# Attention's product with V: plain float32 with masked probabilities stationary, in place of split parts with V stationary

## The edit

The product with V is made with the masked probabilities as they are, in float32: for each of the five blocks of 128 query rows of a tile, a block of `probs` (128 keys x 128 queries) is the stationary operand and V's 65 columns (`v_rows`, float32) stream. The result has queries on the partitions, so that no turn through `o_t` is needed; VectorE scales it from `o_acc` right behind the last product of the head. `probs_hi`, `probs_lo`, `v_hi`, `v_lo`, `o_t`, and what made them, are gone. `probs` is padded with zero columns from 576 to 640. `o_acc` keeps its two banks, now one for each of two heads in turn. The product stays three tiles behind. V is loaded straight to `v_rows`, in an order of its own in DRAM, at other points of the schedule.

```diff
-        v_nat = sb("v_nat", [P, 2, 2, NT, D])
+        sb("behind_raw", [P, 4 * NT * D])
...
-        probs = sb("probs", [P, 4, S])
-        probs_hi = sb("probs_hi", [P, 4, S], F32R)
-        probs_lo = sb("probs_lo", [P, 4, S], F32R)
-        v_hi = sb("v_hi", [P, 2, NT, D + 2], F32R)
-        v_lo = sb("v_lo", [P, 2, NT, D + 2], F32R)
-        o_t = sb("o_t", [P, 2, SP])
+        probs = sb("probs", [P, 4, SP])
+        v_rows = sb("v_rows", [P, U, NT, D + 2])
...
# SyncE: loads of V
-                wait(sp, v_split, h0 - U + 2)
-                sp.dma_start(v_nat[:, pair, :, :, :].rearrange("p g t d -> p g (t d)"),
-                             vh[h0:h0 + 2].rearrange("h p n -> p h n")).then_inc(v_in[pair], 16)
+                wait(sp, pv_done, (h0 - U + 2) * NT)
+                sp.dma_start(v_rows[:, 2 * pair:2 * pair + 2, :, 0:D].rearrange("p g t d -> p (g t) d"),
+                             vh[h0 // 2].rearrange("p (t d) -> p t d", d=D)).then_inc(v_in[pair], 16)
...
# TensorE: the product
-                    wait(pe, lo_done, tile(i, m) + 1)
+                    wait(pe, freed, past("st", i, m))
                     if t == 0:
-                        wait(pe, v_split, head(i, h) + 1)
-                        wait(pe, ot_out, head(i, h))
-                    if t == FULL:
-                        wait(pe, v_tail_done, head(i, h) + 1)
-                    products = ((v_hi, probs_hi), (v_lo, probs_hi), (v_hi, probs_lo)) if t < FULL else ((v_lo, probs_hi), (v_lo, probs_lo))
-                    for a in range(2):
-                        half = slice(a * HALF, a * HALF + HALF)
-                        o = o_acc[0:D + 1, a, 0:HALF]
-                        for n, (values, weights) in enumerate(products):
-                            mm = pe.matmul(o, values[:, h % 2, t, 0:D + 1], weights[:, m % 4, half], start=(t == 0 and n == 0),
-                                           stop=(t == FULL and n == 1))
+                        wait(pe, v_in[h % U // 2], (head(i, h - h % U) // U + 1) * 16)
+                        wait(pe, o_scaled, head(i, h) - 1)
+                    for b in range(NT):
+                        mm = pe.matmul(o_acc[:, h % 2, b * (D + 2):b * (D + 2) + D + 1], probs[:, m % 4, b * P:b * P + P],
+                                       v_rows[:, h % U, t, 0:D + 1], start=(t == 0 and b == 0), stop=(t == FULL), skip_group_check=True)
                     mm.then_inc(pv_done, 1)
...
-                if f is not None and has(i, f - 2, NH, U):
-                    h = f - 2
-                    wait(pe, ot_out, head(i, h) + 1)
-                    for t in range(NT):
-                        mm = pe.transpose(ring[:, place("om", i, f), 0, t * (D + 2):t * (D + 2) + D + 1],
-                                          o_t[0:D + 1, h % 2, t * P:t * P + P], ident[0:D + 1, 0:D + 1])
-                    mm.then_inc(o_turned, 1)
...
# ScalarE
-                        wait(act, lo_done, tile(i, c) - 3)
+                        wait(act, pv_done, tile(i, c) - 3)
...
-                        act.activation(probs_hi[:, m % 4, :], probs[:, m % 4, :], ACT.Copy).then_inc(hi_done, 1)
...
-                    act.activation(v_hi[:, lane, :, 0:D], v_nat[:, pair, lane, :, :], ACT.Copy).then_inc(v_hi_done, 1)
...
-                    act.activation(o_t[0:D + 1, h % 2, 0:S].rearrange("p (a n) -> p a n", a=2), o_acc[0:D + 1, :, 0:HALF],
-                                   ACT.Copy).then_inc(ot_out, 1)
...
# VectorE: scaling of a head
-                if f is not None and has(i, f - 2, NH, U):
-                    h = f - 2
-                    wait(dve, o_turned, head(i, h) + 1)
+                if (c - LAG) % NT == FULL and has(i, (c - LAG) // NT, NH, U):
+                    h = (c - LAG) // NT
                     buf, side = h % U // 2, h % 2
+                    wait(dve, pv_done, tile(i, c - LAG) + 1)
                     wait(dve, x_out[buf], head(i, h - h % U) // U * 32)
-                    o = ring[:, place("om", i, f), 0, 0:NT * (D + 2)].rearrange("p (t n) -> p t n", t=NT)
+                    o = o_acc[:, h % 2, 0:NT * (D + 2)].rearrange("p (t n) -> p t n", t=NT)
...
# GpSimd
-                    pool.tensor_tensor(v_lo[:, lane, :, 0:D], v_nat[:, pair, lane, :, :],
-                                       v_hi[:, lane, :, 0:D].bitcast(F32), ALU.subtract).then_inc(v_split, 1)
...
-                    pool.tensor_tensor(probs_lo[:, m % 4, :], probs[:, m % 4, :], probs_hi[:, m % 4, :].bitcast(F32),
-                                       ALU.subtract).then_inc(lo_done, 1)
```

More of the change, by code:

```diff
@@ L111, in build @@
         s_ready = sem("s_ready"); freed = sem("freed"); max_split = sem("max_split"); max_hi = sem("max_hi")
-        max_turned = sem("max_turned"); max_in = sem("max_in"); max_tail_in = sem("max_tail_in")
+        max_turned = sem("max_turned"); max_in = sem("max_in")
         st_ready = sem("st_ready"); exp_done = sem("exp_done")
-        hi_done = sem("hi_done"); lo_done = sem("lo_done"); pv_done = sem("pv_done")
-        v_split = sem("v_split"); v_tail_done = sem("v_tail_done"); ot_out = sem("ot_out"); o_turned = sem("o_turned")
+        pv_done = sem("pv_done"); o_scaled = sem("o_scaled")
         x_out = [sem(f"x_out{i}") for i in range(2)]
@@ L128, in build @@
             first_terms[name] = raw_done[:, at:at + 2 * PAIRS * cols].rearrange("p (t e) -> p t e", e=cols)
-        v_hi_done = sem("v_hi_done"); den_s = sem("den_s")
+        den_s = sem("den_s")
         attention_only.close()
@@ L384, in build @@
                                    ("lt", n - FIRST_LOGITS_AT, 1),
-                                   ("om", -1 if f is None else n // SL * U + f, NH + 2)):
+                                   ("om", -1 if f is None else n // SL * U + f, NH)):
                 if 0 <= m < total:
@@ L400, in build @@
         FIRST_COUNTS_AT = TILES - 1 + LAG
-        last_use = use("om", 0, NH + 1)
+        last_use = sum(len(v) for v in numbers.values()) - 1
         first_ps, marks_ps = (ring[:, (last_use + 1) % 3, a, :] for a in range(2))
@@ L457, in slot @@
                     load_pair(i, U if c == 0 else U + 2)
-                if c in (NT, 3 * NT) and has(i, 0, NH, U) and has(i, U, NH, U):
-                    load_v_pair(i, U if c == NT else U + 2)
+                if c == 2 * NT + 3 and has(i, 0, NH, U) and has(i, U, NH, U):
+                    load_v_pair(i, U)
+                if c == 3 and i > 0 and has(i, 2, NH, U):
+                    load_v_pair(i, 2)
                 if tile(i, c) in LOAD_FIRST_AT:
@@ L482, in slot @@
                     sp.dma_start(noise_sb[:, :, :], noise.rearrange("(t p) e -> p t e", p=P)).then_inc(route_in, 16)
-                if c in (NT - 1, 3 * NT - 1) and has(i, c // NT - 1, NH, U):
+                if c in (LAG, 2 * NT + LAG) and has(i, c // NT - 1, NH, U):
                     h = c // NT - 1
-                    wait(sp, freed, past("om", i, h + 2))
+                    wait(sp, o_scaled, head(i, h) + 1)
                     g = head(i, h - 1)
@@ L515, in _ @@
             slots(sp, slot_and_rows)
-            sp.wait_ge(freed, past("om", 0, NH + 1))
+            sp.wait_ge(o_scaled, NH)
             rows_stored(NH)
@@ L586, in slot @@
                     if j == 0:
-                        wait(pe, max_in, head(i, c // NT) + 1)
-                        wait(pe, max_tail_in, head(i, c // NT) + 1)
+                        wait(pe, freed, past("om", i, c // NT))
                     for a in range(2):
@@ L648, in slot @@
                 f = max_rows_in(i, c)
-                if f is not None and has(i, f, NH + 2, U):
+                if f is not None and has(i, f, NH, U):
                     place_free(pe, "om", i, f)
-                if f is not None and has(i, f, NH, U):
                     at = ring[:, place("om", i, f)]
@@ L692, in _ @@
             pe.wait_ge(x_in[0], 16)
+            pe.wait_ge(o_scaled, NH)
             turn_late(0)
@@ L702, in _ @@
             mm.then_inc(first_summed, 1)
-            pe.wait_ge(freed, past("om", 0, NH + 1))
+            pe.wait_ge(freed, last_use + 1)
             pe.wait_ge(first_idx_ready, 1)
@@ L878, in exponentials @@
                         wait(act, st_ready, tile(i, c) + 1)
-                        wait(act, lo_done, tile(i, c) - 3)
-                        act.activation(probs[:, c % 4, :].rearrange("p (a n) -> p a n", a=2),
+                        wait(act, pv_done, tile(i, c) - 3)
+                        act.activation(probs[:, c % 4, 0:S].rearrange("p (a n) -> p a n", a=2),
                                        ring[:, place("st", i, c), :, 0:HALF], ACT.Exp, scale=SCALE).then_inc(exp_done, 1)
[L883 to L887, removed]
-                        act.activation(probs_hi[:, m % 4, :], probs[:, m % 4, :], ACT.Copy).then_inc(hi_done, 1)
-                if j == 2:
-                    high_parts()
                 exponentials()
@@ L904, in slot @@
```

(45 more changed lines are left out.)

## The program it belongs to

```python
# q, k, v: (4, 8, 576, 64) float32
scores = scale * np.matmul(q, k.transpose(0, 1, 3, 2))
thresh = np.max(scores, axis=-1, keepdims=True) - tau
scores = np.where(scores >= thresh, scores, -1000000000.0)
scores = scores - np.max(scores, axis=-1, keepdims=True)
attn = np.exp(scores)
attn = attn / (np.sum(attn, axis=-1, keepdims=True) + 1e-09)
return np.matmul(attn, v).astype(np.float32)
```

## Baseline

| | |
|---|---|
| time, median of 3 (lowest to highest) | 1274.05 us (1274.03 to 1275.17) |
| span of the profiled execution | 1276.3 us |
| TensorE busy with matmuls / weight loads | 1233.1 us (97%) / 1128.8 us (88%) |
| VectorE busy | 624.1 us (49%) |
| ScalarE busy | 531.0 us (42%) |
| GpSimd busy | 570.7 us (45%) |

### Profiler output for the unedited kernel

One profiled execution on the slowest core, in us unless ns is written; L12 is line 12 of the kernel. 1 busy time (PEld: TensorE's weight loads), 2 busy tenths in 40 slices (PEclk: granted clock), 3 DMA queues, 4 the chain that ended last, 5 costly groups with the idle time before them and its releaser, 6 DMA issues.

```text
span 1276.3 us, 20214 instructions
## 1 busy us (share of the span) xinstructions
PE 1233.1 (97%) x7666; PEld 1128.8 (88%) x7666; DVE 624.1 (49%) x1254; ACT 531.0 (42%) x953; POOL 570.7 (45%) x411
## 2 busy tenths in 40 slices
PE   7999999999989999999999999999999999999998
PEld 6899999999868889999989998988999999899997
DVE  7888888888778112121212112125454536445443
ACT  6777787777752333233323334323221112112211
POOL 7999999999650635253343434444510101000000
PEclk8999999999989899999999999999999999999999
DMA  6545454544340433342434334353321102000000
GB/s 190 136 129 141 121 149 114 142 121 130 112 113 15 150 115 132 100 149 76 156 95 135 122 101 140 100 158 116 105 65 38 34 1 75 16 0 25 17 1 25
DMA packets 71408, 123.11 MB, mean 96 GB/s; under 512 B 11936, under 2 KB 30880, under 8 KB 71328
## 3 DMA queue, kind: packets, MB, share of 16 engines
q1 hardware_dynamic: 57856, 87.69, 24.0%
q0 software_dynamic: 6080, 19.93, 4.9%
q10 hardware_dynamic: 7392, 14.42, 3.0%
HBM read 82.43 MB, written 19.92 MB: 80 GB/s over the span
## 4 chain that ended last, share of the span: by engine, by line
PE 83%; POOL 6%; ACT 5%; DVE 3%; issue 2%; DMA 1%; ACTq 0%; DVEq 0%
PE h_ps L772 32%; PE y_ps L789 11%; PE y_ps L790 10%; PE y_ps L791 10%; PE o_acc L628 6%; POOL probs_lo L1476 3%; PE ring L579 2%; PE ring L592 2%; PE ring L580 2%; PE ring L593 2%; PE t_ps L750 2%; ACT probs_hi L888 1%; ACT qk_parts L896 1%; POOL region_a L1486 1%; ACT probs L880 1%
## 5 line engine op out<-in xcount | busy, mean ns | idle before, releaser
L772 PE MATMUL h_ps<-x_hi,region_a 128*128 128x384 f32 (+1 forms) x1408 | 338.8, 313 | 3.7 <-DVE x_lo L1368 3.7
L772 PEld LDWEIGHTS h_ps<-x_hi,region_a 128*128 128x128 f32 x1408 | 244.0, 189 | 9.4 <-DVE x_lo L1368 4.3
L1476 POOL TENSOR_TENSOR probs_lo<-probs,probs_hi 128x576 fp32r<-128x576 f32 x160 | 226.7, 1426 | 41.4 <-ACT probs_hi L888 41.2
L772 PE MATMUL h_ps<-x_lo,region_a 128*128 128x384 f32 (+1 forms) x704 | 218.7, 311 | 0.0
L1378 DVE SCALAR_TENSOR_TENSOR h_lo<-h_ps,h_hi 128x256 fp32r<-128x256 f32 (+1 forms) x128 | 62.6, 490 | 302.1 <-ACT h_hi L993 302.1
L996 ACT ACTIVATE h_hi<-act_out 128x384 fp32r<-128x384 f32 (+1 forms) x112 | 53.7, 480 | 305.9 <-DVE act_out L1389 305.9
L789 PE MATMUL y_ps<-region_b,h_hi 128*128 128x512 f32 x436 | 172.5, 396 | 1.5 <-DVE h_lo L1395 1.5
L791 PE MATMUL y_ps<-region_b,h_lo 128*128 128x512 f32 x436 | 170.8, 392 | 0.0
L790 PE MATMUL y_ps<-region_b,h_hi 128*128 128x512 f32 x436 | 170.8, 392 | 0.0
L1462 POOL TENSOR_TENSOR region_b<-stage,region_b 128x1024 fp32r<-128x1024 f32 x40 | 95.8, 2398 | 141.2 <-ACT region_b L869 141.1
L993 ACT ACTIVATE h_hi<-h_ps 128x256 fp32r<-128x256 f32 (+1 forms) x128 | 55.8, 437 | 237.7 <-PE h_ps L772 233.4
(11 more groups left out here) (241 smaller groups left out, 2408.2 us busy)
## 6 DMA issues: line engine op xcount, KB each, us to landing
stage<-in_moe_w SPq DMA_DIRECT2D x56, 512.0 KB, 3.7
qk_parts<-qk_parts SPq DMA_DIRECT2D x120, 160.0 KB, 2.5
qk_raw<-in_qk SPq DMA_DIRECT2D x32, 320.0 KB, 3.4
expert_rows<-rows_out ACTq DMA_DIRECT2D x8, 768.0 KB, 3.8
v_nat<-in_v SPq DMA_DIRECT2D x16, 320.0 KB, 3.3
early<-in_moe_w SPq DMA_DIRECT2D x16, 256.0 KB, 4.3
x_rows<-stage SPq DMA_DIRECT2D x16, 256.0 KB, 3.0
expert_rows<-rows_out ACTq DMA_DIRECT2D x8, 512.0 KB, 2.8
```

Of the source, the lines that this page charges most:

```text
L772: mm = pe.matmul(h_ps[:, c % 2, 0:width], wt, x[kind][:, cc, :], start=(n == 0), stop=(n == 3 * C - 1))
L1476: pool.tensor_tensor(probs_lo[:, m % 4, :], probs[:, m % 4, :], probs_hi[:, m % 4, :].bitcast(F32), ALU.subtract).then_inc(lo_done, 1)
```

## Timing with the edit

Run time went up by 1.6%.

The changed kernel took 1296.9 us where the kernel before took 1275.2 us: 1.0155 times as long (95% interval 1.0136 to 1.0175), 1.5% slower. In two of its five executions the granted clock of TensorE was at half, 1.2 GHz, through the whole attention stage, and the kernel took 1566.6 us; those are left out of the ratio, but one of them is the profiled execution on record (span 1564.7 us). The profile after is therefore read here from a second profile of the same code at full clock, span 1293.4 us beside 1276.3 us before; timed again it took 1294.9 us, a ratio of 1.0146 (1.0131 to 1.0162).

A forecast was written before the change was run, and what follows sets the result against it. TensorE was taken to bound the kernel until the expert layers, at 10.6 us a head; 0.9 us more a head times 32 heads gave 29 us, less some 3 us at the end: 1300 us, range 1235 to 1400.

The forecast's parts named there:

- a head of 10.6 us that would grow by 0.9 us: Attention stage, TensorE: about 5 us a head removed, 5.6 us added, sum 11.4 to 11.5 us; 29 us over 32 heads.
- The waits that left: Attention heads: waits, such as 0.97 us behind GpSimd's subtraction, most of which were to go with the removed steps.
- The price of a float32 matmul: Product with V: two loads of a 128x128 block for each plain float32 matmul, 0.22 to 0.23 us; break-even 0.2 us.
- The 0.11 us of a load: Float32 transposes come every 0.11 us with a block of the same size; loading the block seemed to set that.
- Four passes: Product with V: the skill page's four array passes for true FP32; no row showed how many loads belong to them.
- the case with four loads: Product with V: 0.44 us a matmul, 16.6 us a head, kernel over 1450 us; chance one in eight.
- 5.6 us that stay: Attention stage, TensorE: the part of a head's 10.6 us left after about 5 us are removed.
- The end: Last heads no longer wait for a turn through PSUM: some 3 us back.
- The strongest way to the other side: Product with V: one load a matmul, 0.11 us; TensorE 8.4 us a head, VectorE limits, near 1235 us; faster: 0.30.

## Review

### Why the prediction was right

The forecast was 1300 us, from a head of 10.6 us that would grow by 0.9 us. The kernel took 1294.9 to 1296.9 us at full clock, and the head grew by 0.7 us, from 10.6 to 11.3 us.

- **The main cause.** The product with V became dearer on TensorE, which limits the attention stage. 28 float32r matmuls (3.7 us a head) and five transposes of the output (0.3 us) were replaced by 25 plain float32 matmuls that cost 0.224 us each, 5.6 us a head. The waits that left with them returned only some 0.9 us of the 1.6 us between. Making the product twice added 179 us, that is 0.224 us for each of 800 matmuls and no slack anywhere.
- **The price of a float32 matmul** was taken as two loads of a 128x128 block, 0.22 to 0.23 us. Each did show as two records, whose loads start 0.113 us apart. Streaming 33 columns of V in place of 65 changed nothing (1297.1 us); loading 116 columns of each block in place of 128 shortened the product of a slot from 1.03 to 0.94 us and the kernel to 1282.1 to 1285.6 us. The width of the block sets the pace, as supposed.
- **Luck in the price.** No trace had such a matmul. The 0.11 us of a load were read from float32 transposes of 128x128 blocks in the kernel before, whose distance was put down to the load. The same trace speaks against that reading. The turned outputs also load 128 columns (of 65 rows), but stream 65 in place of 128, and their loads start (0.39 - 0.14) / 4 = 0.06 us apart, where the others' start (0.92 - 0.14) / 7 = 0.11 us apart:

```profile
206.31 0.39 PEld L662 LDWEIGHTS ring<-ident,o_t 65*128 65x128 f32 x5
...
343.11 0.92 PEld L612 LDWEIGHTS ring<-ident,early 128*128 128x128 f32 x8
```

So loading 128 columns doesn't by itself take 0.11 us in a transpose, and one such load lasts 0.14 us there against 0.19 us in the product. That a load of the product costs the same 0.11 us is in part a coincidence, and that there are two of them was a guess that held.
- **Four passes.** The page "FP8 and Floating Point Precision" of the Trainium skill (TensorE Precision Notes) has four passes for true FP32. The trace agrees once V is stationary and 288 columns stream: four records for two matmuls, 0.24 us apart, each nearly twice the 0.13 us of a float32r matmul of that width. Those four passes belong to two loads, so the case with four loads (over 1450 us at full clock) didn't come.
- **The loads' length.** "TensorE: Matmul & The Clock Gate" of the Trainium skill (LDWEIGHTS) gives columns / 1.2 ns for a load, 107 ns for 128 columns. The distances in the product come near it: 0.107 us between matmul records and 0.113 us between loads, and with 116 columns 0.097 us between records ((1.14 - 0.27) / 9). The 0.06 us of the turned outputs do not, and at half clock the product's records stand 0.20 us apart ((2.23 - 0.42) / 9).
- **What was too large.** The head was put at 11.4 to 11.5 us, though the terms, 5.6 us that stay and 5.6 us for the product, make 11.2 us; nothing in the forecast accounts for the rest. The measured head is 11.3 us, with TensorE busy for 240 of 240 us. So the sum was 0.1 to 0.2 us a head too large, 3 to 6 us in all; its own terms would have given some 1291 us, 4 to 6 us too little. The measured 0.7 us a head are 22 us.
- **The end.** 3 us were expected back where the last heads no longer wait for a turn of their output through PSUM. The last product starts 19.8 us later than before (388.5 against 368.7 us) and the first expert layer 18.0 us later (405.0 against 387.0 us), so 1.8 us came back. The product's 19.8 us are short of the 22 us since the kernel before ran some 7 us at half clock early in its profiled execution, which cost it about 3 us (an estimate).
- **The waits that left** were given to GpSimd in the main. The kernel before without GpSimd's subtraction, with as many matmuls as before, took 1266.4 us, only 10 us less. Yet a head's matmuls at their own pace make 9.6 to 9.7 of its 10.6 us, so some 30 us in all were no work (an estimate from 5.3, 3.7 and 0.6 us a head). The copy of the output by ScalarE and pauses before loads that have no named releaser took the place of GpSimd. The changed kernel has none of these steps, and all of the waiting went.
- **The strongest way to the other side**, near 1235 us, needed a product that costs one load a matmul. It costs two, so VectorE (193 us busy of 240) never became the limit.
- **What was not foreseen** is that the clock can stay at half. The forecast's range ended at 1400 us; two of its five executions took 1566 us, outside of it, and nothing in it pointed there.

The arrangement and the number format can be told apart. Plain float32 with V stationary and the probabilities streaming, as the kernel before has them, took 1285.2 us. Of the loss of 19 to 20 us, about ten are thus the price of four passes over 2 x 288 columns a tile against three products of parts, less the waits saved; the other ten come from blocks of 128 columns loaded for only 65 streamed.

### What to carry to other kernels

Before replacing split float32r products by plain float32, count both sides of a matmul: here it cost two loads of its stationary block and four passes of its columns, whichever was longer (0.11 us a load of 128 columns, 0.24 us for two passes of 288). Of the two operands, it paid to keep the narrow one stationary and stream the long one (1285.2 against 1294.9 us): with 128x128 blocks and 65 streamed columns the load takes about twice as long as the streaming. Take the price of a load from an operation of the same kind, since a transpose with a block of the same width is not one. Where TensorE is the limit, dropping a product of parts that the tolerance doesn't need, and the copies that it takes, is worth more than either arrangement in plain float32 (1236.5 us with the probabilities rounded once).

### What the runs showed of the hardware that was not expected

**The clock after a pause depends on what follows it.** In both kernels TensorE waits for VectorE early on. In the trace of the kernel before (1.38 us) and in one of the changed kernel (1.37 us, the execution of 1566.6 us) the granted clock then falls to 0.50, 1.2 GHz. The length of the pause alone doesn't decide it: in the changed kernel's other trace TensorE waited 1.81 us at that place and the clock stayed at 1.00. Stretches of the kernel before; the last number but two is the clock:

```profile
20.00:24.00 4.00, 4.00 (x19) 3.95 (x19) 2.42 (x5) 2.21 (x4) 4.00 (x3) 0.50 0.92 286
24.00:28.00 4.00, 4.00 (x26) 3.97 (x25) 2.15 (x5) 2.82 (x7) 4.00 (x4) 0.73 0.36 76
28.00:32.00 4.00, 4.00 (x32) 4.00 (x31) 3.42 (x8) 3.49 (x8) 3.42 (x4) 1.00 0.36 82
```

The changed kernel, in the execution of 1566.6 us:

```profile
20.00:24.00 4.00, 4.00 (x20) 4.00 (x19) 2.69 (x4) 1.88 (x3) 1.75 (x3) 0.50 1.05 310
24.00:28.00 4.00, 4.00 (x22) 4.00 (x22) 1.18 (x4) 1.33 (x3) 1.23 (x1) 0.50 0.22 44
...
580.00:600.00 20.00, 20.00 (x94) 20.00 (x93) 9.40 (x18) 4.61 (x8) 1.11 (x2) 0.50 0.27 80
```

In the kernel before, whose float32r matmuls of 288 columns follow each other closely, the clock came back within some 7 us. With the mix of 128x128 blocks and 65 streamed columns it didn't for 590 us, though TensorE was busy throughout; where the clock was full, it stayed full with the same mix. That costs 270 us. In the changed kernel with 48 more score matmuls in a row at the eleventh tile (6.4 us at full clock) the clock came back in the middle of them, and all six executions took 1300.5 to 1318.5 us. In three of the six, by their times and mean clocks, it had hardly fallen or not at all. With the product in float32r, so with half as many records of it, the same burst raised the clock too, but it fell again at 64 to 68 us, behind a wait of 2.10 us for VectorE. The section on the clock in "TensorE: Matmul & The Clock Gate" of the Trainium skill ties the full clock to how busy TensorE has been; here the busy share alone, 20.00 of 20.00 us at 0.50, does not tell the two apart. What in the mix holds the clock down was not taken apart.

**A change of the block's width can cost more than it saves.** Loading 64 columns instead of 128 in the fifth block of each tile made the kernel 28 us slower than the changed one, 0.17 us a tile, with the first narrow load starting 0.4 us behind the last wide one at half clock, where 0.2 us is usual; 116 columns in all blocks had no such delay. That the switch of width is what costs was not tested apart.
